# A fused attention and two-layer MLP kernel: weight passes, the first token split and ScalarE's order at the layer change are moved

### What is the reference?

```python
# q, k, v: 4 batches x 8 heads x 576 positions x 64, float32
q_d = q.reshape(B, H, Sd, 4, D).mean(axis=3)      # k_d, v_d alike
out_up = np.repeat(softmax_attention(q_d, k_d, v_d), 4, axis=2)
scores = np.where(np.abs(i - j) < 4, scale * q @ k.T, -1e6)
x = out_up + softmax(scores) @ v                   # -> x: 2304 tokens x 512
h = x @ w_in1                                      # 512 x 2048
x = (h * sigmoid(h)) @ w_out1                      # 2048 x 512
h = x @ w_in2
out = np.where(h > 0, h, exp(min(h, 0)) - 1) @ w_out2
```

### What was edited?

Order and placement of the weight passes, the first split and the layer change.

1. The passes over w_in1 in the prologue start a slot earlier and end in slot 9 instead of 11; the maximum, its spread and the scale are placed before the last slot's work instead of in front of it.
2. The first tile's tokens are split in four pieces of one column block each, where there were two pieces of one and three blocks; the filler matmuls before them go from 16 to 10.
3. In tile 0, the lower halves of w_out1 stand one place behind its upper halves.
4. For the last tile of layer 1, ACT splits layer 2's first tokens before the second product's output, and the upper halves of w_out2 stand between its output copies instead of behind them. The spread of the token maximum there comes four f steps earlier.

```diff
-        WARM_START, WARM_SLOT, WARM_SPLIT = 9, 0, 16
+        WARM_START, WARM_SLOT, WARM_SPLIT = 9, 0, 10
...
-        SPLIT1_AT = [14, 15, 17, 18, 20, 22, 24, 26]
+        HI1_AT, LO1_AT = [14, 15, 17, 19, 21, 23, 25, 27], [15, 16, 18, 20, 22, 24, 26, 28]
...
-            for i, c in splits_at(t, place):
+            for i, c in splits_at(t, place, LO1_AT):
                 dve_weight_lo(dve, i, c)
...
-            for i, c in splits_at(t, place):
+            for i, c in splits_at(t, place, HI1_AT):
                 act_weight_hi(act, i, c)
...
-        XS_PIECES = [slice(0, 1), slice(1, KC)]
+        def xs_pieces(n):
+
+            return [slice(c, c + 1) for c in range(KC)] if isinstance(n, int) and n == 0 else [slice(0, 1), slice(1, KC)]
...
+                if f == 0 and c < len(pieces):
+                    pe.wait_ge(xs_ready, xs_count(n, c))
...
-                    if spread is not None and f // 4 == (3 if hf is None else 0):
+                    if spread is not None and f // 4 == (2 if hf is None else 0):
...
-        MAX_SLOT = {0: 7, 2: 8, 4: 9, 6: 10}
-        SUM_SLOT = {1: 7, 3: 8, 5: 9, 7: 11}
+        MAX_SLOT = {0: 6, 2: 7, 4: 8, 6: 9}
+        SUM_SLOT = {1: 6, 3: 7, 5: 8, 7: 9}
...
             for k in range(SLOTS):
-                if k == SLOTS - 1:
+                slot_pe(pe, 0, k, SEG, first=True)
+                if k == SLOTS - 2:
                     pe_weight_spread(pe, 0)
-                slot_pe(pe, 0, k, SEG, first=True)
...
-                if k == SLOTS - 1:
+                slot_dve(dve, 0, k, SEG, first=True)
+                if k == SLOTS - 3:
                     dve_weight_top(dve, 0)
+                if k == SLOTS - 2:
+                    dve_first_max(dve, 0)
                     dve_weight_scale(dve, 0)
-                slot_dve(dve, 0, k, SEG, first=True)
-                if k == SLOTS - 2:
-                    for n in range(3):
+                    for n in range(1, 3):
                         dve_first_max(dve, n)
...
-                act_split(act, 0 if attention else 1, t + 1, t + 1 if attention else 0)
+                act_split(act, 0, t + 1, t + 1)
                 act_out1(act, t, KC - 1)
...
-            tile(NT1 - 1, False)
+            hidden1(NT1 - 1, False)
+            act_split(act, 1, NT1, 0)
             act.wait_ge(o_used, STEPS * DUOS)
-            for c in range(WCH):
-                act_weight_hi(act, 3, c)
+            for d in range(KC):
+                for c in (2 * d, 2 * d + 1):
+                    act_weight_hi(act, 3, c)
+                act_out1(act, NT1 - 1, d)
```

More of the change, by code:

```diff
@@ L628, in sums_at, with splits_at @@
                 yield t + 1, SEEN_AT.index(place)
-        def splits_at(t, place):
-            if t == 0 and place in SPLIT1_AT:
-                yield 1, SPLIT1_AT.index(place)
+        def splits_at(t, place, first):
+            if t == 0 and place in first:
+                yield 1, first.index(place)
             if t in (3, 4) and place in SPLIT2_AT:
@@ L678, in dve_keep_scale, with xs_count @@
             dve.tensor_scalar(x_col(YNOW), x_col(YINV), w_scl[:, 2 * layer + 1, WREC:WREC + 1], None, ALU.mult)
-        XS_PIECES = [slice(0, 1), slice(1, KC)]
+        def xs_pieces(n):
+            return [slice(c, c + 1) for c in range(KC)] if isinstance(n, int) and n == 0 else [slice(0, 1), slice(1, KC)]
+        def xs_count(n, j):
+            return j + 1 if isinstance(n, int) and n == 0 else 2 * n + j + 1 + KC - 2
         FIRST_PARTS = [(slice(0, 2), slice(0, HALF), STEPS + 2),
@@ L720, in dve_split @@
                               ALU.mult, ALU.mult).then_inc(x_scale_steps, 1)
-            for j, cs in enumerate(XS_PIECES):
-                dve.wait_ge(x_hi, 2 * n + j + 1)
+            for j, cs in enumerate(xs_pieces(n)):
+                dve.wait_ge(x_hi, xs_count(n, j))
                 dve.scalar_tensor_tensor(out=xs[:, 1, cs], in0=src[:, cs], scalar=x_col(XSCALE),
@@ L730, in act_split @@
             act.wait_ge(x_scale_steps, NSCALE * n + 3)
-            for cs in XS_PIECES:
+            for cs in xs_pieces(n):
                 act.activation(xs[:, 0, cs], src[:, cs], ACT.Copy, scale=x_col(XSCALE)).then_inc(x_hi, 1)
@@ L744, in pe_hidden @@
             h = H1 * layer + FC * t + f
-            if f == 0:
-                pe.wait_ge(xs_ready, 2 * n + 1)
+            pieces = xs_pieces(n)
             if fresh and f % FG == 0:
@@ L752, in pe_hidden @@
             for c in range(KC):
-                if f == 0 and c == 1:
-                    pe.wait_ge(xs_ready, 2 * n + 2)
+                if f == 0 and c < len(pieces):
+                    pe.wait_ge(xs_ready, xs_count(n, c))
                 for a, b in PARTS:
@@ L1133, in _, with hidden1 @@
                 act_weight_hi(act, 0, c)
-            def tile(t, attention, n=None):
+            def hidden1(t, attention, n=None):
                 for f in range(FC):
@@ L1143, in tile @@
                 act_high(act, 0, t, FC - 1)
+            for t in range(NT1 - 1):
+                hidden1(t, True, n=t)
                 for place in range(FC, 2 * FC):
@@ L1146, in tile @@
                         act_out1(act, t, (place - FC) // 5 - 1)
-                    for k, half in slots_in(attention, place, t):
+                    for k, half in slots_in(True, place, t):
                         slot_act(act, 2 * t + 2, k, SEG, half)
-                    act_weights_at(act, n, place)
-                act_split(act, 0 if attention else 1, t + 1, t + 1 if attention else 0)
+                    act_weights_at(act, t, place)
+                act_split(act, 0, t + 1, t + 1)
                 act_out1(act, t, KC - 1)
-            for t in range(NT1 - 1):
-                tile(t, True, n=t)
-            tile(NT1 - 1, False)
+            hidden1(NT1 - 1, False)
+            act_split(act, 1, NT1, 0)
             act.wait_ge(o_used, STEPS * DUOS)
-            for c in range(WCH):
-                act_weight_hi(act, 3, c)
+            for d in range(KC):
+                for c in (2 * d, 2 * d + 1):
+                    act_weight_hi(act, 3, c)
+                act_out1(act, NT1 - 1, d)
             def tile2(t, first, last):
```

### Where does the old version spend its time?

The page is one execution under the profiler, slowest core; times in us unless marked ns, Lnnn a source line. Parts: engine busy times, 40 slices in busy tenths (PEclk is TensorE's granted clock), DMA queues, the critical chain, the costliest instruction groups (busy, mean ns, idle before and its releaser), DMA issues.

```text
span 927.8 us, 17657 instructions
## 1 busy us (share of the span) xinstructions
PE 888.9 (96%) x6621; PEld 587.5 (63%) x6621; DVE 498.5 (54%) x1201; ACT 471.8 (51%) x1301; POOL 102.4 (11%) x139
## 2 busy tenths in 40 slices
PE   6797899999999999999999989999999999999998
PEld 4565567777777777777778855455455464554553
DVE  5786468366484675763734457337155174271540
ACT  4785637657575474562644357235164172361540
POOL 5301223102141012320110000000000000000000
PEclk9999899999999999999999999999999999999999
DMA  9801231513412223110000400000000000000000
GB/s 257 295 19 53 97 118 53 165 50 129 135 40 73 60 66 111 32 36 14 2 2 1 182 1 1 12 23 1 23 11 0 34 0 11 23 0 23 12 1 34
DMA packets 26534, 51.09 MB, mean 55 GB/s; under 512 B 1952, under 2 KB 9312, under 8 KB 26464
## 3 DMA queue, kind: packets, MB, share of 16 engines
q1 hardware_dynamic: 26464, 50.16, 17.0%
HBM read 45.43 MB, written 4.72 MB: 54 GB/s over the span
## 4 chain that ended last, share of the span: by engine, by line
PE 84%; ACT 6%; DVE 5%; issue 4%; DMA 1%; POOL 0%; ACTq 0%; SPq 0%; DVEq 0%
PE psum L756 36%; PE psum L857 20%; PE psum L807 19%; PE psum L302 3%; PE psum L256 2%; PE psum L276 2%; PE psum L249 1%; ACT prob L361 1%; ACT region L595 1%; DVE region L600 1%; ACT prob L355 1%; PE psum L294 1%; ACT g_words L773 1%; ACT region L588 1%; DVE g_words L339 1%
## 5 line engine op out<-in xcount | busy, mean ns | idle before, releaser
L756 PE MATMUL psum<-xs_words,region 128*128 128x288 f16 (+1 forms) x2688 | 394.1, 304 | 7.0 <-DVE region L844 4.6
L756 PEld LDWEIGHTS psum<-xs_words,region 128*128 128x128 f16 x2688 | 258.3, 98 | 126.9 <-issue 13.1
L807 PE MATMUL psum<-g_words,region 128*128 128x288 f16 x1536 | 205.1, 288 | 1.9 <-DVE region L600 1.9
L857 PE MATMUL psum<-region,g_words 128*128 128x512 f16 x864 | 188.3, 379 | 0.0
L807 PEld LDWEIGHTS psum<-g_words,region 128*128 128x128 f16 x1536 | 147.0, 98 | 41.4 <-issue 2.6
L857 PEld LDWEIGHTS psum<-region,g_words 128*128 128x128 f16 x864 | 84.5, 98 | 100.2
L838 DVE TENSOR_SCALAR region<-region 128x384 f32<-128x384 f32 x96 | 34.5, 360 | 130.7 <-ACT region L829 130.7
L383 POOL TENSOR_TENSOR prob<-prob,stat 96x408 f32<-96x408 f32 (+1 forms) x80 | 62.7, 784 | 367.0 <-DVE stat L376 367.0
L829 ACT ACTIVATE region<-psum,x_scl 128x384 f32<-128x384 f32 x96 | 55.8, 581 | 58.9 <-PE psum L756 58.9
L361 ACT ACTIVATE prob<-g_words,stat 96x102 f32<-96x102 f32 x192 | 70.1, 369 | 9.6 <-DVE stat L344 9.6
L793 DVE SCALAR_TENSOR_TENSOR g_words<-gs,g_words 128x288 f16<-128x288 f32 x128 | 70.6, 551 | 0.0
(11 more groups left out here) (81 smaller groups left out, 750.0 us busy)
## 6 DMA issues: line engine op xcount, KB each, us to landing
x_all<-in_w_out SPq DMA_DIRECT2D x16, 512.0 KB, 8.1
x_all<-in_w_in SPq DMA_DIRECT2D x16, 512.0 KB, 4.1
region<-in_w_out SPq DMA_DIRECT2D x10, 512.0 KB, 7.4
region<-in_v_win SPq DMA_DIRECT2D x16, 306.0 KB
region<-in_k_t SPq DMA_DIRECT2D x8, 582.0 KB, 4.7
region<-in_q_t SPq DMA_DIRECT2D x16, 288.0 KB, 3.7
out<-region SPq DMA_DIRECT2D x18, 256.0 KB, 2.0
region<-in_w_in SPq DMA_DIRECT2D x8, 512.0 KB, 17.0
```

What stands on the lines that cost most here:

```text
L756: mm = pe.matmul(dst, w[:, a, f // FG, c, P * (f % FG):P * (f % FG) + P], xs[:, b, c, :], start=(c == 0 and (a, b) == (0, 0)), stop=(c == ...
L807: mm = pe.matmul(dst, w_out1_parts[:, a, d, f, :], g1[:, b, f, :], start=(f == 0 and (a, b) == (0, 0)), stop=(f == FC - 1 and (a, b) == PA ...
L857: mm = pe.matmul(dst, g2[:, b, f, P * o:P * o + P], w_out2_parts[:, a, f, :], start=(f == 0 and (a, b) == (0, 0)), stop=(f == FC - 1 and ( ...
```

### What were the times without the change?

| What | Value |
|---|---|
| median of 3 runs | 928.95 us (928.93 to 931.38) |
| profiled execution: its own time, its span | 929.56 us, 927.8 us |
| PE busy | 888.9 us, 96% of the span |
| DVE busy, ACT busy, POOL busy | 498.5 us, 471.8 us, 102.4 us |
| chain that ended last: PE, ACT, DVE, issue | 84%, 6%, 5%, 4% |
| second product of tile 0, 81.6 to 103 us: PE busy, granted clock | 16.04 of 21.40 us, 0.92 |
| second product of tile 0, 103 to 126 us: PE busy, granted clock | 19.00 of 23.00 us, 0.93 |
| start of layer 2, 556 to 562 us: PE busy, granted clock | 6.00 of 6.00 us (29 matmuls), 0.72 |
| later in layer 2's first tile, 562 to 568 us: PE busy, granted clock | 6.00 of 6.00 us (38 matmuls), 1.00 |
| PE's wait for the first piece of w_out1 | 1.9 us |
| PE's wait for the token maximum of tile 1 | 1.8 us |

### What was expected?

PE, busy for 96% of the span, was taken to set the end, so only its idle or reduced-clock time could be won. 928.95 - 6 - 5 - 2.5 = 915.5 us, between 910 and 921.

### What happened to the run time?

Change in run time: -1.3%.

The kernel after takes 916.49 us (median of 4 runs, 915.36 to 918.51) against 928.94 us before (4 runs, 927.11 to 931.38). The ratio is 0.9868 with a 95% interval of 0.9852 to 0.9885: 12.45 us less. The profiled execution after took 918.51 us, the longest of its four, so its trace shows a little less gain than the median: the span fell by 11.1 us, from 927.8 to 916.7 us.

The account below looks back on a forecast made before the run.

Parts of the forecast that it names:

- the layer change: Start of layer 2: PE's 4.60 us stop and about 1.8 us of slower matmuls both go, 6 us.
- the prologue's figure: Prologue: earlier passes and finer pieces remove most of PE's waits of 1.89 and 0.96 us, 2.5 us.
- Tile 0's second product: Tile 0, layer 1: lower halves a place later end four PE stops, 7.5 us in all; 5 us net.
- The losses by waiting: Tile 0: later first w_out1 piece, and last lower half before the token maximum, cost 1.3 us each.
- the reduced clock: Tile 0's second product: clock of 0.92 and 0.93, worth some 3 us more to be won.
- The way to the other side: Earlier passes wait for chunks, late w_out1 pieces stop PE some 2 us at eight tile 0 places: 932 us; chance 0.03.

### Why was the prediction right?

The main cause is shown: PE stood idle at fixed places because ACT and DVE, which take their work in program order, had a row of weight pieces in front of what PE waited for. The largest single part is the layer change. With ScalarE's order there alone the kernel took 921.28 us against 927.76 us, 6.5 of the 12.45 us; with the early token split but the eight weight halves still behind the output copies it took 929.55 us, and PE's stop of 4.60 us stayed. The Trainium skill, page "PSUM — Partial Sum Buffer", section "Engine vs sequencer instructions", says that the queues of ScalarE and VectorE are strict first-in, first-out. The traces agree: ACT, with eight halves in a row from 542.03 us, left four full banks standing and PE idle for 4.60 us.

The other two parts together are worth about 6 us (ratio 0.9933 to 0.9868), and how they share it depends on the order in which they are added. The lower halves on top of the layer change brought the ratio to 0.9894, 0.39% or 3.6 us, and the early prologue the last 2.5 us (919.38 against 916.84 us, run beside each other). The other way round, the prologue on top of the layer change brought nothing (921.44 against 921.28 us, though with late inputs in the profiled execution and runs from 919.75 to 924.33 us) and the lower halves all of it. So the mechanism was right, and that the forecast of 915.5 us came within 1 us of 916.49 is in part luck: the layer change was forecast a little too low, tile 0 too high by the first route and too low by the second, and the prologue's figure came true only in part by the way given.

**The layer change** was forecast at 6 us: a stop of 4.60 us plus about 1.8 us in which the next matmuls ran slowly. Measured alone it was 6.5 us. Both terms hold: after the change the 192 matmuls of the first product run without a wait, in 31.36 us, at a granted clock of 1.00. What was worth the time is the room between the output copies, where ACT had been idle 5.38 and 5.60 us at a time.

**Tile 0's second product** was forecast at 5 us net. The terms given do not add up to that: 7.5 us of stops at the slots and 3 us of reduced clock to be won, less 1.3 us each at the first weight piece and at the token maximum, make 7.9 us, and another 2.9 us were taken off without a reason. It came out at 3.6 us by the ratios of the runs, at 2.2 to 4.3 us in the profiles (from the end of the first product to the first matmuls of tile 1), and at 6 us where the lower halves alone were put back. The gross gain was 7.8 us instead of 10.5: from the second group of 12 matmuls with w_out1 to the thirteenth, tile 0 took 32.62 us in the profile after, against 40.44 before, with 2.6 us of short waits left. The losses by waiting were sized well, 1.25 and 1.07 us. The term that was mis-sized is the reduced clock, which the prediction let go with the stops. It came back behind the two waits that had grown: in the first profile of the whole change 12 matmuls took 2.61 us where 1.63 is usual, and 36 took 6.25 us where 4.57 had sufficed. The slow matmuls there cost 3.0 us in two of the three profiles with these longer waits and 1.2 us in the third. When the first lower half and the last pair were put one place earlier, those waits were 1.90 and 1.85 us, neither slowdown came, and the kernel took 912.42 us, a ratio of 0.9841 against 0.9868. Putting all lower halves back gave 921.44 us, with the stops at the slots again.

**The prologue** was forecast at 2.5 us, as most of a wait of 1.89 us for the maximum of w_in1 and one of 0.96 us for the first tokens. With the prologue alone undone the kernel took 2.5 us more, but not by that path alone. The two waits went, to nothing and 0.27 us. Against this, PE's waits in the attention slots ahead of them grew from 2.0 us to 3.4 us (2.8 in the second profile), and its wait for the first tokens' maximum from 1.04 to 1.30 us; the prediction's sum has no term for either. So the end of the first product moved by only 1.2 to 1.4 us: it came at 67.58 and 67.60 us with the new prologue, at 68.76 us with the layer change alone and at 69.01 us with the prologue alone undone. Between the profiles before and after it had moved by 2.17 us, but the kernel before, with the same prologue as the one with the layer change alone, ran 1.0 us behind that one from its first attention work on (GpSimd's first addition of v rows began at 10.91 us, against 9.92). The rest of the 2.5 us came behind the first piece of w_out1, where the clock was reduced in one of the two profiles, and whether it belongs to the prologue is open.

**The way to the other side**, that the earlier passes would wait for their transfers and the late pieces would stop PE at every place, was real in kind and small in size. These two rows of the timeline of the kernel after are such waits, with the idle time and its releaser in brackets:

```profile
26.81 1.22 DVE L561 TENSOR_REDUCE w_max<-region 128x1 f32<-128x1024 f32 x1 [0.90 <-DMA region<-in_w_in]
...
28.06 1.06 ACT L588 ACTIVATE region<-region 128x1024 f32<-128x1024 f32 x1 [1.12 <-DMA region<-in_w_in]
```

DVE stood 0.90 us and ACT 1.12 us for chunks that had not landed, where before neither waited for one; in another kernel with the same prologue DVE stood 2.90 us. In the same stretch PE's waits in the slots grew by 1.4 us. And of the eight late pieces only the first held PE for long: the profile after has 3.15 us there and 0.33 us at one more.

### What carries over to other kernels?

Look for a row of independent work (here eight weight halves) that stands in front of the first item of the next stage on an in-order engine, and spread it over the idle time that the same engine has between the items of the stage before. When a producer and a consumer piece are moved apart by a place, the middle of the row gains and its two ends may pay: look at what waits for the first piece and what stands behind the last. A stop of TensorE should be priced with the slow matmuls that may follow, and a change that removes four stops and lengthens two wins back only part of that.

### What did the runs show of the hardware that was not expected?

The same wait was followed by different clocks. PE's wait for the first piece of w_out1 was 3.14 to 3.15 us in three profiles with the late first piece. In the first profile of the whole change the 12 matmuls behind it took 2.61 us and the next 12 took 1.95; with the old prologue 1.97 and 2.59; in the second profile of the whole change 1.63 and 1.64, at a granted clock of 1.00 from 74 to 80 us where the other two show 0.72. Shorter stops show the same: in the kernel before, one stop of 1.69 us in tile 0 was followed by 12 matmuls in 1.64 us and another of 1.69 us by 12 in 2.65. Behind PE's wait for the token maximum the slowdown came each time in those three profiles, where the wait was 2.91 to 2.92 us (36 matmuls in 5.74 to 6.25 us), and never in the five others, where it was 1.85 us (4.57 us). Behind the longest wait, 4.60 us at the layer change, the clock fell both times it was there: 0.72 over the 6 us from 556 us before the change, 0.55 over the 6 us from 554 us with the token split alone moved. A stop of a few microseconds thus has a price that varies from run to run by more than a microsecond.

The slow matmuls of 384 columns behind the stop of 4.60 us start 0.32 us apart, the usual ones 0.16 us, and with the token split alone moved the granted clock is 0.50 in each microsecond from 554 to 559 us. The Trainium skill, page "TensorE: Matmul & The Clock Gate", section "What's actually happening", says that the clock gate gives TensorE one of two levels, 1.2 or 2.4 GHz. These rows agree with that: a value such as 0.72 is a mean over a stretch that holds both.

The input transfers came at different times. GpSimd's first addition of v rows began at 9.88 to 12.70 us in the eight profiles of this study, although the programs are the same up to there; in two of them it stood 1.89 and 2.56 us for its rows. How much of this reaches the end of the prologue differs too. In the second profile of the whole change the rows came 2.1 us later than in the first (11.98 against 9.88 us), and the first product ended at the same time (67.60 and 67.58 us). In the kernel whose rows came last, and where DVE also stood 2.90 us for a chunk of w_in1, it ended 3.5 us later. So a passage that waits on transfers cannot be sized from one pair of profiles.
